# Two result buffers in the expert stage, weight fetches issued ahead of gathers, the first four token blocks weighed on VectorE, and three quarters of h's blocks copied by ScalarE

## The diff under test

The result buffer becomes two, used in turn, with a semaphore of its own for each one's stores. ScalarE copies the first half of h's columns, as before, and half of the blocks of the other half. The copies of the last two results go from VectorE to ScalarE. The gathers of late tiles, which stood between two experts' loads, now stand behind the first three fetches of a load. The weighing of the first four blocks goes from GpSimd (three operations each) to VectorE (two each). The first dense products do all products of the high input part first and wait for the low part after that. The loops of ScalarE are unrolled by two, that of GpSimd fully.

```diff
-            y_row = sb("y_row", [P, DM], where=room)
+            y_row = sb("y_row", [P, 2, DM], where=room)
...
-            def load_weights(source, e, par):
+            def load_weights(source, e, par, between=None):
                 for c in range(STAGES - 1):
                     fetch(source, c)
+                if between:
+                    between()
...
-            gather_tiles(2 * NT, 2 * NT + 2)
-            load_weights(lambda c: weight_piece(3, c), 3, 1)
-            gather_tiles(2 * NT + 2, TILES)
+            load_weights(lambda c: weight_piece(3, c), 3, 1, lambda: gather_tiles(2 * NT, 2 * NT + 2))
+            load_weights(lambda c: weight_piece(4, c), 4, 0, lambda: gather_tiles(2 * NT + 2, TILES))
...
             for i in range(NT):
-                if i == TW:
-                    for m in range(TW):
-                        combine_early(m)
...
+            def h_rest_out(t, bank=h_bank):
+                act.wait_ge(h_done, t + 2)
+                for to, of in rest_blocks(bank, 0):
                     last = nc.scalar.activation(to, of, ACT.Relu)
                 last.then_inc(h_ready, 1)
...
+            def tile(t, buf):
+                act.wait_ge(h_done, t + 1)
+                xT_hi_out(t)
+                h_rest_out(t - 1)
+                hT_hi_out(t - 1, t)
+                store_row(t - 2, buf)
+                h_out(t)
...
+            for t, bank in ((TILES - 2, y_bank), (TILES - 1, last_y_bank)):
+                act.wait_ge(y_ready, t)
+                act.wait_ge(tiles_done, t + 2)
+                act.wait_ge(y_stored[t % 2], 16 * (t // 2))
+                nc.scalar.copy(y_row[:, t % 2, :], bank).then_inc(y_ready, 1)
...
-            def y_out(t, first=False, bank=y_bank):
+            def y_out(t, buf, used, bank=y_bank):
                 dve.wait_ge(tiles_done, t + 2)
-                if not first:
-                    dve.wait_ge(y_stored, 16 * t)
-                nc.vector.tensor_copy(y_row[:], bank).then_inc(y_ready, 1)
+                if not isinstance(used, int) or used:
+                    dve.wait_ge(y_stored[buf], 16 * used)
+                nc.vector.tensor_copy(y_row[:, buf, :], bank).then_inc(y_ready, 1)
...
-                for to, of in h_blocks(bank, range(QUADS // 2, QUADS)):
+                for to, of in rest_blocks(bank, 1):
                     last = nc.vector.tensor_scalar_max(to, of, 0.0)
...
+            for m in range(TW):
+                combine(0, m)
             for m in range(TW):
                 f_xT_out(0, m, 0)
...
+            def f_first_by_parts(half):
+                pe.wait_ge(f_xT_hi_ready, TW // 2 * (half + 1))
+                # all products with f_xT_hi, of chunks 0 and 1
+                pe.wait_ge(f_xT_lo_ready, TW // 2 * (half + 1))
+                # all products with f_xT_lo
```

More of the change, by code:

```diff
@@ L108, in build @@
         table = sb("table", [1, 2, TILES], I32)
-        free_at = sb("free_at", [1, E], I32)
-        sb("to_a_line", [P, 80])
+        free_at = sb("free_at", [1, E + 1], I32)
+        sb("to_a_line", [P, 79])
         with ExitStack() as room:
@@ L179, in build @@
             xT_lo = sb("xT_lo", [P, KD, P], F32R, where=room)
-            sb("under_hT", [P, F], where=room)
+            h_parts = sb("h_parts", [P, QUADS, F // QUADS], where=room)
             hT_hi = sb("hT_hi", [P, KF, P], F32R, where=room)
@@ L184, in build @@
             last_hT_lo = sb("last_hT_lo", [P, KF, P], F32R, where=room)
-            h_parts = sb("h_parts", [P, QUADS, F // QUADS], where=room)
-            y_row = sb("y_row", [P, DM], where=room)
+            sb("under_y", [P, DM], where=room)
+            y_row = sb("y_row", [P, 2, DM], where=room)
         with ExitStack() as room:
@@ L231, in build @@
         hT_hi_ready = sem("hT_hi_ready"); hT_lo_ready = sem("hT_lo_ready")
-        y_ready = sem("y_ready"); y_stored = sem("y_stored")
+        y_ready = sem("y_ready"); y_stored = [sem(f"y_stored{i}") for i in range(2)]
         last_staged = [sem(f"last_staged{i}") for i in range(STAGES)]
@@ L235, in build @@
         first_picked = [sem(f"first_picked{i}") for i in range(TW)]; picked = [sem(f"picked{i}") for i in range(2)]
-        first_term = sem("first_term"); pool_term = sem("pool_term"); spare_filled = sem("spare_filled"); combined = sem("combined")
+        first_term = sem("first_term"); spare_filled = sem("spare_filled"); combined = sem("combined")
         f_x_turned = sem("f_x_turned"); f_xT_hi_ready = sem("f_xT_hi_ready"); f_xT_lo_ready = sem("f_xT_lo_ready")
@@ L268, in build, with h_blocks, first_half_blocks, rest_blocks @@
         HALF_C = KF // 2
-        def h_blocks(bank, js):
+        def h_blocks(bank, js, quads=range(QUADS)):
             return [(h_parts[j * QUAD:(j + 1) * QUAD, a, :], bank[a * QUAD:(a + 1) * QUAD, j * (F // QUADS):(j + 1) * (F // QUADS)])
-                    for j in js for a in range(QUADS)]
+                    for j in js for a in quads]
+        def first_half_blocks(bank):
+            return h_blocks(bank, range(QUADS // 2))
+        def rest_blocks(bank, half):
+            return h_blocks(bank, range(QUADS // 2, QUADS), range(half * QUADS // 2, (half + 1) * QUADS // 2))
         def chunks_of(a, half):
@@ L455, in _ @@
                 sp.wait_ge(y_ready, t + 1)
-                sp.dma_start(ys_dram[t * P:(t + 1) * P, :], y_row[:]).then_inc(y_stored, 16)
+                sp.dma_start(ys_dram[t * P:(t + 1) * P, :], y_row[:, t % 2, :]).then_inc(y_stored[t % 2], 16)
             sp.wait_ge(tiles_done, TILES + 1)
@@ L648, in _ @@
             load_weights(lambda c: weight_piece(2, c), 2, 0)
-            gather_tiles(2 * NT, 2 * NT + 2)
-            load_weights(lambda c: weight_piece(3, c), 3, 1)
-            gather_tiles(2 * NT + 2, TILES)
[L652 to L655, removed]
+            load_weights(lambda c: weight_piece(3, c), 3, 1, lambda: gather_tiles(2 * NT, 2 * NT + 2))
+            load_weights(lambda c: weight_piece(4, c), 4, 0, lambda: gather_tiles(2 * NT + 2, TILES))
+            load_weights(lambda c: weight_piece(5, c), 5, 1)
+            for e in range(6, E):
+                load_weights(lambda c: weight_piece(e, c), e, e % 2)
             load_weights(lambda c: half_piece(0, c), HALF_A, HALF_A % 2)
@@ L660, in _ @@
                 pool.wait_ge(xs_stored[r], 16 * ((TILES - FIRST - r + RING - 1) // RING))
-            pool.wait_ge(y_stored, pool.value_load(free_at[0:1, E - 1:E], min_val=16, max_val=16 * TILES))
+            stores = [pool.value_load(free_at[0:1, E - 1 + buf:E + buf], min_val=16, max_val=8 * (TILES + 1)) for buf in range(2)]
+            pool.wait_ge(y_stored[0], stores[0])
             settled()
[L664 to L671, removed]
+            pool.wait_ge(y_stored[1], stores[1])
+            settled()
             for i in range(NT):
-                if i == TW:
-                    for m in range(TW):
-                        combine_early(m)
                 if i >= TW:
@@ L821, in h_out @@
                 act.wait_ge(h_half, t + 1)
-                act.wait_ge(h_turned, t)
-                for to, of in h_blocks(bank, range(QUADS // 2)):
+                if not isinstance(t, int) or t:
+                    act.wait_ge(h_turned, t)
+                for to, of in first_half_blocks(bank):
+                    nc.scalar.activation(to, of, ACT.Relu)
+            def h_rest_out(t, bank=h_bank):
+                act.wait_ge(h_done, t + 2)
+                for to, of in rest_blocks(bank, 0):
                     last = nc.scalar.activation(to, of, ACT.Relu)
@@ L836, in hT_hi_out, with store_row @@
                 nc.scalar.copy(hT_hi[:].rearrange("p c m -> p (c m)"), hT_bank[:]).then_inc(hT_hi_ready, 1)
-            def store_row(t):
+            def store_row(t, buf):
                 act.wait_ge(y_ready, t + 1)
-                act.dma_start(ys_dram[t * P:(t + 1) * P, :] if isinstance(t, int) else ys_dram[bass.ds(t * P, P), :], y_row[:]).then_inc(y_stored, 16)
+                act.dma_start(ys_dram[t * P:(t + 1) * P, :] if isinstance(t, int) else ys_dram[bass.ds(t * P, P), :], y_row[:, buf, :]).then_inc(y_stored[buf], 16)
+            def tile(t, buf):
[5 more added lines that the diff above has]
+                h_out(t)
             xT_hi_out(0)
             xT_hi_out(1, other_xT_bank, other_xT_hi)
[L845 to L848, removed]
+            h_out(0)
+            h_rest_out(0)
             xT_hi_out(2)
@@ L851, in _ @@
             h_out(1, other_h_bank)
+            h_rest_out(1, other_h_bank)
             act.wait_ge(h_turned, 2)
@@ L856, in _ @@
             h_out(FIRST - 1)
+            h_rest_out(FIRST - 1)
             hT_hi_out(FIRST - 1, 2)
             act.wait_ge(spare_filled, 16)
-            store_row(0)
+            store_row(0, 0)
             h_out(FIRST)
[L861 to L867, removed]
+            store_row(1, 1)
+            with act.Fori(0, (TILES - FIRST - 2) // 2) as j:
+                tile(2 * j + FIRST + 1, 0)
```

(54 more changed lines are left out.)

## The computation

```python
# 1536 tokens, d_model 512, 8 experts, f 1024; dense d_ff 2048
x = attention(q, k, v)                              # (1536, 512)
top2, top2_w = two best of noisy x @ w_gate, softmax of the two
for e in range(E):
    h = np.maximum(x[mask] @ w1[e], 0.0)            # mask: tokens that chose e
    out[mask] += top2_w[mask, k, None] * (h @ w2[e])
h = out @ w_in
return np.maximum(0.01 * h, h) @ w_out
```

## The kernel as it stood

| | |
|---|---|
| time, median of 3 runs | 747.12 us |
| the profiled execution: its own time / its span | 749.14 us / 747.5 us |
| TensorE busy | 717.1 us (96% of the span) |
| VectorE / ScalarE / GpSimd busy | 457.2 / 295.0 / 364.8 us |
| expert stage, about | 139 to 471.6 us of the span |
| dense layer, about | from 471.4 us on |
| one h block, VectorE (L1156) / ScalarE (L824) | 422 ns / 377 ns, 240 in each group |
| transpose of h (L1164), VectorE | 2082 ns |
| one copy to `y_row` (L1134) | 666 ns |
| y store: issue to landing, median / longest | 2.0 / 8.0 us |

### Its profile

One profiled execution on the slowest core, in us unless ns is written; L12 is line 12 of the kernel. 1 busy time (PEld: TensorE's weight loads), 2 busy tenths in 40 slices (PEclk: granted clock), 3 DMA queues, 4 the chain that ended last, 5 costly groups with the idle time before them and its releaser, 6 DMA issues.

```text
span 747.5 us, 13216 instructions
## 1 busy us (share of the span) xinstructions
PE 717.1 (96%) x4147; PEld 585.7 (78%) x4148; DVE 457.2 (61%) x766; ACT 295.0 (39%) x602; POOL 364.8 (49%) x313
## 2 busy tenths in 40 slices
PE   7888899979999999999999999899999999999998
PEld 6666667858888878888888887788888888888886
DVE  2786765966887887888788788263433233332223
ACT  4576774524344434434433443262222222212121
POOL 6286854648969488887879797601120011000000
PEclk9999999999999999999999999999999999999999
DMA  9898674996273743627363724440121000010001
GB/s 178 160 230 199 185 273 139 290 333 240 87 228 112 203 148 118 207 75 245 117 235 126 239 84 127 161 150 15 42 57 56 1 28 28 0 56 0 2 0 57
DMA packets 88116, 97.77 MB, mean 131 GB/s; under 512 B 47112, under 2 KB 64688, under 8 KB 88048
## 3 DMA queue, kind: packets, MB, share of 16 engines
q1 hardware_dynamic: 69904, 45.53, 21.8%
q0 software_dynamic: 12464, 43.79, 18.7%
q10 hardware_dynamic: 5712, 7.99, 2.9%
HBM read 75.43 MB, written 23.59 MB: 132 GB/s over the span
## 4 chain that ended last, share of the span: by engine, by line
PE 43%; POOL 28%; DMA 11%; issue 11%; DVE 3%; SPq 2%; ACT 1%; POOLq 1%; ACTq 0%; DVEq 0%
POOL w_lo L591 14%; POOL w_hi L589 8%; PE p L1634 6%; PE p L1636 6%; PE p L1635 6%; PE p L1649 6%; PE p L1651 6%; PE p L1650 6%; DMA stage<-in_moe_w 5%; DMA v_win<-in_v 3%; DMA x_by_tile<-x_ring 1%; POOL stage L544 1%; DMA x_ring<-x_tokens,token_of 1%; POOL x_ring L634 1%; ACT scores L694 1%
## 5 line engine op out<-in xcount | busy, mean ns | idle before, releaser
L591 POOL TENSOR_TENSOR w_lo<-stage,w_hi 128x1024 fp32r<-128x1024 f32 x56 | 134.6, 2403 | 4.7
L1156 DVE TENSOR_SCALAR h_parts<-p 32x256 f32<-32x256 f32 x240 | 101.3, 422 | 41.0 <-PE p L1535 38.1
L1236 DVE SCALAR_TENSOR_TENSOR f_h<-p,f_h 128x512 f32<-128x512 f32 x48 | 33.2, 691 | 120.6 <-ACT f_h L882 120.6
L824 ACT ACTIVATE h_parts<-p 32x256 f32<-32x256 f32 x240 | 90.4, 377 | 27.9 <-PE p L1535 25.4
L1535 PE MATMUL p<-w_hi,hT_hi 128*128 x232 | 91.1, 393 | 4.6 <-DVE y_row L1134 4.6
L1535 PE MATMUL p<-w_hi,hT_lo 128*128 x232 | 90.8, 392 | 0.0
L1535 PE MATMUL p<-w_lo,hT_hi 128*128 x232 | 90.7, 391 | 0.0
L836 ACT CAST hT_hi<-p 128x1024 fp32r<-128x1024 f32 x29 | 29.5, 1017 | 150.5 <-DVE p L1164 142.9
L1535 PE MATMUL p<-w_hi,xT_hi 128*128 x224 | 87.2, 389 | 0.9 <-POOLq L594 0.9
L1535 PE MATMUL p<-w_lo,xT_hi 128*128 x224 | 87.1, 389 | 0.0
L1535 PE MATMUL p<-w_hi,xT_lo 128*128 x224 | 87.1, 389 | 0.0
(11 more groups left out here) (241 smaller groups left out, 1303.9 us busy)
## 6 DMA issues: line engine op xcount, KB each, us to landing
stage<-in_moe_w POOLq DMA_DIRECT2D x48, 512.0 KB, 4.7
w_land<-in_moe_w SPq DMA_DIRECT2D x16, 512.0 KB, 5.2
y_by_tile<-y_row ACTq DMA_DIRECT2D x29, 256.0 KB, 2.1
x_by_tile<-x_ring SPq DMA_DIRECT2D x28, 256.0 KB, 5.1
x_row<-x_by_tile SPq DMA_DIRECT2D x112, 64.0 KB, 2.4
v_win<-in_v SPq DMA_DIRECT2D x8, 384.0 KB, 5.6
x_tokens<-x_out SPq DMA_DIRECT2D x12, 256.0 KB, 6.6
out<-f_y SPq DMA_DIRECT2D x9, 256.0 KB, 2.0
```

Of the source, the lines that this page charges most:

```text
L591: pool.tensor_tensor(w_lo[:, par, cols], stage[:, c % STAGES, :], w_hi[:, par, cols].bitcast(F32), ALU.subtract).then_inc(lo_split, 1)
L824: last = nc.scalar.activation(to, of, ACT.Relu)
L1156: last = nc.vector.tensor_scalar_max(to, of, 0.0)
```

## Expected

TensorE was taken to bound the kernel (96% busy); 4.6 + 1.7 + 0.9 + 1.4 + 2.9 + 1.6 = 13.1 us gave 734.0. With 0.8 us left for remainders, it predicted 734.8 us, 8 times in 10 between 732.8 and 738.5.

## On the chip

New time over old: 0.9928, so faster.

The changed kernel takes 740.21 us, the median of 6 runs (738.73 to 742.9), against 746.3 us for the kernel before in the 6 runs beside it (743.59 to 747.42). The ratio is 0.9928, with a 95% interval of 0.9903 to 0.9953: faster by 6.1 us by the medians (5.4 us by the ratio), where 12.3 us had been forecast, and outside the stated range. The profiled execution took 740.73 us, and its span is 739.0 us.

The account below looks back on a forecast made before the run.

Parts of the forecast that it names:

- the first term of the sum: Tile 2's second product at 157.6 us: a second buffer removes its 4.6 us wait, and 1.7 us of slow clock.
- Predicted 0.9: Expert stage: one 0.9 us wait for an expert's weights, late because gathers stood ahead of the fetches, goes.
- Predicted 1.4: Last tile: the 1.4 us wait for the low part of h shrinks away, as VectorE copies four blocks fewer.
- the rebalanced copies: Expert loop: the rebalanced h copies by themselves give nothing there, since TensorE never waited for them.
- Predicted 2.9: Dense layer: the 2.9 us wait for GpSimd's weighing goes; VectorE does a block in about half of 3.35 us.
- Predicted 1.6 for the clock: Behind the dense layer's wait for the weighing: 1.6 us of slow clock (0.57) comes back with the wait.
- 0.8 us for remainders: Where the dense layer begins: 0.8 us left, since ScalarE copies the last result before it can round inputs.
- The strongest way to the other side: Every tile: ScalarE's four added copies delay rounding; 0.6 us in each of 27 tiles, about 751 us; slower: 0.03.

## Afterwards

### Why the prediction was right in direction and half off in size

**The step that failed was the first term of the sum: that the 4.6 us wait for the result buffer, with the 1.7 us of slow clock behind it, would come off the end.** It did come off where it stood. In the trace of before, tile 6 began 67.5 us after the first expert product; in that of after, TensorE was ready for it at 61.3 us (the wait began at 183.25 us, the first expert product was at 121.91). But tile 6 is the first tile of expert 2, and its weights were ready only at 65.0 us. TensorE waited 4.0 us, and 1.2 GHz followed for another 4 us. When the clock was back, the lead over before was 0.4 us (the second product that follows began at 194.50 - 121.91 = 72.6 us against 196.59 - 123.64 = 73.0). So in this trace 5.8 of the 6.2 us were handed back within 12 us of time. With the two buffers as the only change (and the loops unrolled for them) the kernel took 743.98 us against 744.73 us, a ratio of 0.9992 (0.997 to 1.0015): no gain that can be measured. But the one trace of that kernel waited only 0.4 us at expert 2, so its time alone doesn't say where the gain went.

The prediction had checked the weights of later experts but not those of expert 2. The numbers were in the trace of before: the fourth piece was split at 185.8 us and tile 6 began at 191.15 us. That is a slack of 5.3 us, and the prediction took 6.3 us out ahead of it. Even by those numbers a wait of 1 us was due. The rest came because the weights themselves came later: ready 62.2 us after the first expert product before, 65.0 us after. The first piece was fetched 1.1 us later in that count, and its fetch took 9.1 us from issue to arrival, against 7.5 us before, with the DMA engines busy all the time. In the five traces in which neither expert 2's fetches nor the gathers ahead of them were moved, the weights were ready 61.2 to 65.0 us after the first expert product, while TensorE with two buffers wants them at about 61.1 us.

**That expert 2's weights cost a good part of the shortfall** was shown by taking the cause of the wait away. With ten gathers moved from ahead of these weights to behind later fetches, the changed kernel took 737.38 us against 741.53 us for the changed kernel unaltered on the same chip; the ratios to before were 0.9898 (0.9858 to 0.9937) and 0.9976 (0.9948 to 1.0005). That is 4.2 us by the medians and 5.8 us by the ratios. In the trace no wait was left in the whole expert stage, and from the first expert product to the end it took 610.9 us, 13.0 us less than before: the sum forecast for the change, 13.1 us, but for a kernel with one edit more. With the weights fetched earlier and the gathers left where they were, GpSimd sat in its gathers for 6.3 us, waiting for a slot of the ring, and TensorE still waited 0.9 us.

**Another part of the shortfall isn't at expert 2, and its cause stays open.** With the gathers later, the timed runs gained 7.9 us over before by the medians, not the 13.0 us that the trace saved behind the first expert product. In the second trace of the changed kernel it is 11.2 us against 3.7, and with the two buffers alone 8.2 us against 0.7. Only the first pair of traces fits its medians, with 6.8 us against 6.1. From the other three an estimate: some 5 to 7.5 us go elsewhere and, if the traces are typical of the timed runs, ahead of the first expert product, where the comparison of the traces starts. The prediction put the cost of the change ahead of that product at nothing, without a reason. One thing does differ there, in all eight traces. The row of the page on the eight 384 KB loads of `v_win` in the attention stage (median us from issue to landing), in the kernel before and in the changed one:

```profile
v_win<-in_v SPq DMA_DIRECT2D x8, 384.0 KB, 5.6
```
```profile
v_win<-in_v SPq DMA_DIRECT2D x8, 384.0 KB, 6.7
```

It is 5.4 to 5.7 us in the three kernels with one result buffer and 6.3 to 6.7 us in the five with two, for the same bytes. Those five share the second buffer, the allocations moved for it and the unrolled loops; no run changed one of these alone. What the slower loads cost isn't shown: the first expert product began at 120.35 to 123.64 us in the three kernels and at 121.91 to 125.80 us in the five, and the ranges overlap. But the trace of before is of an execution of 749.14 us, longer than all 44 timed ones of that kernel; at its medians of 744.73 to 746.3 us the product would come at about 119 to 121 us, an estimate that puts the whole difference ahead of it.

**The main cause of the gain that was measured is the end of the expert stage.** In the first pair of traces the lead of the changed kernel, from the first expert product on, grows from 0.4 us behind tile 6 to 6.8 us at the end in these steps:

- 1.2 us at expert 4, whose weights no longer wait behind gathers. Predicted 0.9.
- 1.6 us at the last tile, since the low part of h is there when TensorE asks. Predicted 1.4. In the three kernels with h's blocks copied half and half but another part changed, this wait was still 1.3 us; the rebalanced copies removed it and, as forecast, did nothing in the loop.
- 3.3 us where the dense layer begins, since VectorE weighs a block in 1.18 us and is through before the last tile ends. Predicted 2.9.
- 0.3 us in the first dense products. Predicted 1.6 for the clock: it came back with 1.3 (the first two chunks took 5.98 us instead of 7.30), and 0.9 were lost again. By doing all high parts first, both chunks now finish together, so the third finds no free bank and waits for VectorE. The prediction had left 0.8 us for remainders here, for another reason (ScalarE's copy of the last result); the amount fits, the reason doesn't.

These steps are 6.4 us, and with the 0.4 us that the buffer kept 6.8 us; the medians differ by 6.1. That the two agree is luck in part, since in the other trace of the changed kernel the lead was 11.2 us. The front of the dense layer as the only change gave a ratio of 0.9961 (0.9941 to 0.9981), 2.9 us (3.7 by the medians), with the wait for the weighing gone and the 0.9 us wait present, so it doesn't need the other parts.

The strongest way to the other side, that ScalarE's added copies hold up every tile, didn't happen. TensorE has no wait for ScalarE in the expert stage, and ScalarE is idle for 52.3 us before its h copies, waiting for TensorE.

The fetch's 9.1 us fit the Trainium skill, *DMA: Bandwidth & Descriptors*, section *Issuing engines are not separate DMA queues*, which says that transfers started by ScalarE, SyncE and GpSimd all run on the same 16 DMA engines and interleave. The trace agrees: gathers and fetches of GpSimd, stores of SyncE and y stores of ScalarE shared the stretch from 150 to 176 us at a DMA share of 0.95 to 1.02, and a y store that takes 2.0 us at best took up to 8.5 us there.

What stays open besides the part ahead of the first expert product. How much is handed back at expert 2 differs by execution: the wait was 4.0 us in one trace of the changed kernel and 1.6 us in the other, and 0.4 us in the one with the two buffers alone. Which of the transfers decides it wasn't isolated. The ratio of the changed kernel was 0.9928 in one comparison and 0.9976 in another, which just meet.

### What to carry to other kernels

Before you count a wait as gained, follow every engine that feeds the one that waits to its next meeting with it, and take the slack there off the gain. Here the weight loader had 5.3 us of slack 29 us later, and in one trace 5.8 us of a gain of 6.2 were lost. When two waits hide each other, removing one shows nothing and the second has to go with it; what stands ahead of the loader in its own queue (here ten gathers for tiles whose first products came more than 100 us after the fetch) is the thing to move, not only the fetch. A loop order that makes several results finish together can cost the time of their reader, once. And compare what a trace saves behind a common instruction with what the timed runs save: where the two differ by 5 us, as here, something ahead of it has changed too.

### What the runs showed of the hardware that was not expected

Not every wait of TensorE was followed by the slow clock. After waits of 4.6 us (for `y_row`), 4.0 us (for expert 2) and 2.7 us behind transposes with pauses between them (TensorE busy 2.08 us of 5) the next 4 us were granted 0.57; after waits of 1.6 us (for expert 2, the second trace), 0.9 us and 0.4 us they were granted 1.00. So a long wait here cost its length and about 1.3 to 1.8 us more, and to shorten it was enough in the second trace. The Trainium skill, *TensorE: Matmul & The Clock Gate*, section *What's actually happening*, says of the two levels that "the default state is throttled, and activity releases the throttle", and that recent activity sets which is granted; these rows agree.

The other surprise is the spread: ten executions of the changed kernel lay between 738.08 and 747.28 us, and 25 of the kernel before, which never waits for expert 2, between 739.06 and 748.48. It goes with the mean granted clock of the execution, which was 0.997 in the shortest of the ten and 0.986 in the longest. One stretch of 4 us at 0.57 lowers that mean by 0.002 (an estimate: 0.43 x 4 us in 740), so it would take about five more such stretches, and not one wait for weights, to separate them. In the traces slow stretches of this kind also stand in the attention stage, as at 20 to 40 us with the gathers later (0.84). The first expert product came up to 5.5 us apart in eight traces. Differences of 2 us between two single traces of whole kernels mean little here; from a common instruction on they can be read.
